# Start of an attention + two-MLP kernel: minima ahead of sums, a fourth early weight split, six unread products

### What does this kernel compute?

```python
# batch 4, heads 8, seq 576, head dim 64; d_model 512, first MLP 2048 wide, second 1536; all float32
out_d = sm_attn(q_d, k_d, v_d)               # pooled by 4 along the sequence
out_up = np.repeat(out_d, factor, axis=2)
mask = np.abs(pos[:, None] - pos[None, :]) < factor
scores = np.where(mask, scale * q @ k.T, -1e9)
out_local = softmax(scores) @ v              # row maximum subtracted, as in sm_attn
x = (out_up + out_local) as (B * S, H * D)   # 2304 x 512
h = x @ w_in
r = np.maximum(h, 0.0)
x = (s * (r * r) + b) @ w_out                # first MLP
return ((x @ w_a) * (x @ w_b)) @ w2          # second MLP
```

### What does the change do?

VectorE does the minima of unit u + 1 ahead of the sums of unit u, and ScalarE the exponentials of unit u + 1 ahead of the copies of unit u. TensorE issues the scores of unit u + 2 ahead of the turns and values of unit u. High halves of four weight blocks, not three, are split ahead of the first slot, the low halves of three at other ticks; the loads and splits of later blocks are counted anew. Six matmuls into bank 3, which nothing reads and which the first up product overwrites, stand ahead of slot 0; they wait for unit 3's turned weights to be copied and for the first block's high half.

```diff
--- before.py
+++ after.py
@@ -33,8 +33,9 @@
 BOOT_TICKS = 34
 TURN_SKEW = 3
 BOOT_SKEW = 5
-BOOT_BLOCK_TICKS = (-13, -8, -2)
-BOOT_BLOCKS = len(BOOT_BLOCK_TICKS)
+BOOT_HI_TICKS = (-13, -8, -4, -3)
+BOOT_LO_TICKS = (-10, -6, -1)
+WARM = 6
 
 GB = 3
 
@@ -472,12 +473,11 @@
             load_vwin(4)
             load_block1(4)
             load_q(5)
-            load_block1(5)
 
             for slot in range(SLOTS):
                 c, f = divmod(slot, F1)
                 if c == 0 and f % 2 == 1:
-                    for block in range(f + 5, min(f + 7, F1)):
+                    for block in range(f + 4, min(f + 6, F1)):
                         load_block1(block)
                 for g in (2 * slot, 2 * slot + 1):
                     for u in range(PAIRS, NU - 1):
@@ -619,8 +619,6 @@
                 mm.then_inc(o_ready, 1)
 
             def attention(g):
-                for u in at_tick(g, 12, 7):
-                    values(u)
                 for u in at_tick(g, 0, -5, TURN_SKEW):
                     if leads(u):
                         turn_k(u)
@@ -628,10 +626,12 @@
                     turn_q(u)
                 for u in at_tick(g, 3, 0):
                     scores(u)
-                for u in at_tick(g, 10, 6):
+                for u in at_tick(g, 13, 6):
                     turn_local(u)
-                for u in at_tick(g, 10, 6):
+                for u in at_tick(g, 13, 6):
                     turn_pooled(u)
+                for u in at_tick(g, 13, 7):
+                    values(u)
 
             def up_matmuls(c, f):
                 past(pe, r_ready, F1 * c + f)
@@ -665,8 +665,16 @@
 
             pe.wait_ge(ident_in, 16)
             pe.wait_ge(kT_clear, 1)
+            def warm():
+
+                pe.wait_ge(ptl_taken, PAIRS)
+                pe.wait_ge(w_hi, 1)
+                for _ in range(WARM):
+                    nc.tensor.matmul(HB[:, 0:HALF], wi(HI, 0, 0), block1(HI, 0)[:, 0:HALF], start=True, stop=True)
+
             for g in range(-BOOT_TICKS, 0):
                 attention(g)
+            warm()
             for slot in range(SLOTS):
                 attention(2 * slot)
                 up_matmuls(*divmod(slot, F1))
@@ -788,14 +796,14 @@
                 nc.scalar.activation(xs(HI, c % 2)[:, p], xf[:, u % 2], ACT.Copy).then_inc(x_hi, 1)
 
             def attention(g):
+                for u in at_tick(g, 6, 2):
+                    exp_local(u)
+                for u in at_tick(g, 6, 3):
+                    exp_pooled(u)
                 for u in at_tick(g, 11, 6):
                     take_local(u)
                 for u in at_tick(g, 11, 6):
                     take_pooled(u)
-                for u in at_tick(g, 6, 2):
-                    exp_local(u)
-                for u in at_tick(g, 8, 3):
-                    exp_pooled(u)
                 for u in at_tick(g, 13, 7):
                     take_up(u)
                 for u in at_tick(g, 14, 8):
@@ -868,8 +876,8 @@
                .then_inc(q_in[0], 16)
             for g in range(-BOOT_TICKS, 0):
                 attention(g)
-                if g in BOOT_BLOCK_TICKS:
-                    split_w_hi(BOOT_BLOCK_TICKS.index(g))
+                if g in BOOT_HI_TICKS:
+                    split_w_hi(BOOT_HI_TICKS.index(g))
             act.wait_ge(sb_in, 32)
             for slot in range(SLOTS):
                 c, f = divmod(slot, F1)
@@ -880,7 +888,7 @@
                 attention(2 * slot + 1)
                 split_g_hi(slot)
                 if c == 0 and f % 2 == 0:
-                    for block in range(f + 3, min(f + 5, F1)):
+                    for block in range(max(f + 2, len(BOOT_HI_TICKS)), min(f + 4, F1)):
                         split_w_hi(block)
                 if c == NCH - 1:
                     for piece in early_pieces(f):
@@ -1005,16 +1013,16 @@
                                         ALU.subtract).then_inc(x_lo, 1)
 
             def attention(g):
+                for u in at_tick(g, 4, 0):
+                    minima(u)
+                for u in at_tick(g, 9, 3):
+                    weigh_local(u)
+                for u in at_tick(g, 9, 4):
+                    weigh_pooled(u)
                 for u in at_tick(g, 14, 7):
                     take_values(u)
                 for u in at_tick(g, 15, 9):
                     split_x_lo(u)
-                for u in at_tick(g, 8, 3):
-                    weigh_local(u)
-                for u in at_tick(g, 9, 4):
-                    weigh_pooled(u)
-                for u in at_tick(g, 4, 0):
-                    minima(u)
                 for u in at_tick(g, 1, -4, TURN_SKEW):
                     if leads(u):
                         sum_k(u)
@@ -1064,14 +1072,14 @@
             dve.wait_ge(mask_in_sem, 32)
             for g in range(-BOOT_TICKS, 0):
                 attention(g)
-                if g in BOOT_BLOCK_TICKS:
-                    split_w_lo(BOOT_BLOCK_TICKS.index(g))
+                if g in BOOT_LO_TICKS:
+                    split_w_lo(BOOT_LO_TICKS.index(g))
             dve.wait_ge(sb_in, 32)
             for slot in range(SLOTS):
                 c, f = divmod(slot, F1)
                 attention(2 * slot)
                 if c == 0 and f % 2 == 1:
-                    for block in range(f + 2, min(f + 4, F1)):
+                    for block in range(max(f + 1, len(BOOT_LO_TICKS)), min(f + 3, F1)):
                         split_w_lo(block)
                 if f == 2 and c > 0:
                     take_acc(c - 1)
```

### What does the profiler show before the change?

One profiled execution on the slowest core, in us unless ns is written; L12 is line 12 of the kernel. 1 busy time (PEld: TensorE's weight loads), 2 busy tenths in 40 slices (PEclk: granted clock), 3 DMA queues, 4 the chain that ended last, 5 costly groups with the idle time before them and its releaser, 6 DMA issues.

```text
span 994.9 us, 18268 instructions
## 1 busy us (share of the span) xinstructions
PE 962.3 (97%) x6896; PEld 899.5 (90%) x6896; DVE 609.9 (61%) x1075; ACT 469.0 (47%) x1112; POOL 195.4 (20%) x228
## 2 busy tenths in 40 slices
PE   6699999999999999999999999999999999999998
PEld 5589999999999999999999989999889998899996
DVE  5778656556656656555637676556765557656552
ACT  4667544545454545454434544344533334543432
POOL 2200211001210011200034072222262222222210
PEclk9699999999999999999999999999999999999999
DMA  8245220111300122101041132222442222322201
GB/s 197 86 142 148 67 68 19 43 48 38 91 20 22 41 73 61 44 18 50 8 152 33 56 127 64 64 72 70 131 133 74 65 64 64 127 65 64 66 30 64
DMA packets 129351, 71.40 MB, mean 72 GB/s; under 512 B 63248, under 2 KB 120304, under 8 KB 129264
## 3 DMA queue, kind: packets, MB, share of 16 engines
q1 hardware_dynamic: 128224, 69.94, 24.5%
q10 hardware_dynamic: 1040, 0.29, 0.1%
HBM read 60.76 MB, written 9.44 MB: 71 GB/s over the span
## 4 chain that ended last, share of the span: by engine, by line
PE 81%; ACT 8%; DVE 6%; issue 3%; DMA 1%; SPq 0%; POOL 0%; ACTq 0%; DVEq 0%
PE bank L704 23%; PE bank L662 18%; PE bank L648 18%; PE bank L720 14%; ACT sml L763 2%; PE bank L561 2%; PE bank L616 1%; PE bank L567 1%; PE bank L599 1%; PE bank L609 1%; ACT smp L754 1%; DVE wx L1119 1%; PE bank L541 1%; DMA out<-y 1%; DVE wx L1028 1%
## 5 line engine op out<-in xcount | busy, mean ns | idle before, releaser
L704 PE MATMUL bank<-wx 128*128 128x384 f32 x1512 | 294.4, 337 | 1.9 <-DVE c L1112 0.8
L704 PEld LDWEIGHTS bank<-wx 128*128 128x128 f32 x1512 | 268.7, 188 | 19.8 <-ACT u L931 1.6
L648 PE MATMUL bank<-wx 128*128 128x288 f32 x1536 | 231.4, 300 | 0.8 <-ACT relu L851 0.8
L662 PE MATMUL bank<-g_hi,wx 128*128 128x288 f32 x1024 | 231.9, 302 | 0.0
L648 PEld LDWEIGHTS bank<-wx 128*128 128x128 f32 x1536 | 212.3, 190 | 4.6 <-ACT relu L851 1.0
L720 PE MATMUL bank<-wx 128*128 128x512 f32 x648 | 181.4, 398 | 3.7 <-DVE wx L1119 3.1
L662 PEld LDWEIGHTS bank<-g_hi,wx 128*128 128x128 f32 x1024 | 171.4, 188 | 3.5
L1163 POOL TENSOR_TENSOR raw<-raw 128x256 f32<-128x256 f32 x144 | 111.6, 796 | 312.8 <-DMA raw<-in_moe_w_out 309.9
L662 PE MATMUL bank<-g_lo,wx 128*128 128x288 f32 x512 | 151.5, 296 | 0.0
L720 PEld LDWEIGHTS bank<-wx 128*128 128x128 f32 x648 | 116.9, 187 | 23.9 <-DVE wx L1119 10.3
L1033 DVE TENSOR_TENSOR wx<-raw,wx 128x768 fp32r<-128x768 f32 x108 | 106.7, 1014 | 40.3 <-ACT wx L833 39.6
(11 more groups left out here) (69 smaller groups left out, 923.7 us busy)
## 6 DMA issues: line engine op xcount, KB each, us to landing
raw<-in_moe_w_b SPq DMA_DIRECT2D x72, 128.0 KB, 2.2
raw<-in_moe_w_a SPq DMA_DIRECT2D x72, 128.0 KB, 2.3
raw<-in_moe_w_out SPq DMA_DIRECT2D x36, 256.0 KB, 2.8
vnat<-in_v SPq DMA_DIRECT2D x32, 144.0 KB
o_transposed<-o_sb SPq DMA_DIRECT2D x8, 576.0 KB, 3.1
o_raw<-o_transposed SPq DMA_DIRECT2D x6, 768.0 KB, 5.3
out<-y SPq DMA_DIRECT2D x18, 256.0 KB, 2.2
natq<-in_q SPq DMA_DIRECT2D x63, 72.0 KB, 2.1
```

The source lines that it names most:

```text
L648: mm = nc.tensor.matmul(HB[:, 0:HALF], wi(w, kd, f), xs(x, c % 2)[:, kd], start=(kd == 0 and j == 0), stop=(kd == KD - 1 and j == 2))
L662: mm = nc.tensor.matmul(ACC[o][:, 0:HALF], wo(w, f, o), g[:, slot % GB, :], start=(f == 0 and j == 0), stop=(f == F1 - 1 and j == 2))
L704: mm = nc.tensor.matmul(dst, left(w, n, a, kd), right(x, i)[:, kd * HC:(kd + 1) * HC], start=(opens and kd == 0 and m == 0), stop=(kd == K ...
```

### How fast was the old version?

| what | value |
|---|---|
| measured, median of 3 | 998.17 us (997.8 to 999.19) |
| profiled execution, its own time | 996.64 us |
| its span | 994.9 us |
| TensorE busy | 962.3 us (97%) |
| VectorE busy | 609.9 us (61%) |
| ScalarE busy | 469.0 us (47%) |
| chain that ended last, share of TensorE | 81% |

### What was expected?

TensorE was taken as full from about 60 us, so kernel time moves by what the start gives up. Terms 2.1 + 1.5 + 2.0 + 1.4 = 7.0 us gave 991.2 us, range 987.3 to 995.0.

### Did it help?

The edit hardly moved the run time (-0.37%).

The changed kernel takes 995.02 us (median of 6 runs, 994.47 to 996.29) where the kernel before takes 998.18 us; the ratio is 0.9963, with a 95% interval of 0.9948 to 0.9979. It is faster by 0.21 to 0.52%. The profiled execution took 995.72 us, its span was 993.9 us.

A forecast was written before the change was run, and what follows sets the result against it.

The forecast's parts named there:

- TensorE is full from 60 us on: From about 60 us TensorE is busy without a break (5.00 of 5.00 us), so kernel time moves by the start's saving.
- 2.1 us from moving the first low half behind unit 3's sum: Before unit 3's sum, VectorE waits 1.84 us, then spends 1.22 us on the low half; moving it saves about 2.1 us.
- 1.5 us from running minima and exponentials ahead: First units: next unit's minima and exponentials run beside this unit's sums and turns; estimated 1.5 us over four units.
- 2.0 us from slot 0 without two high halves: Slot 0, before unit 4's values: two high halves take ScalarE 1.99 us, TensorE is held 2.13 us; about 2.0 us goes.
- 1.4 us from the clock under the first up product: First up product took 3.25 us, the second 1.86 us; six unread products may raise the clock, 1.4 us at most.
- cost nothing unless x comes at once: Ahead of the first up product: the six unread products run while TensorE would wait for unit 3's x, costing nothing otherwise.

### Why was the prediction right in direction and more than twice too large?

The main cause of the gain is the new place of the weight splits. With the loads and splits put back as they were, and the new order and the six products kept, the kernel took 1000.46 us and the ratio to the kernel before rose from 0.9963 to 1.0017: nothing of the gain is left. Of the 5.4 us between the two ratios, 3.63 us are seen at the first down product, and where the others go stays open. With only the low half of the first weight block put back ahead of unit 3's sum, the ratio was 0.9986 and the first down product came at 57.63 us and not at 55.57. The order alone, without the new splits and the unread products, was slower than the kernel before (1.0017, interval 1.0003 to 1.0030). The old order with the new splits and the unread products took 0.9975 of that kernel's time, so most of the gain is there without the new order.

The forecast was 991.2 us, range 987.3 to 995.0, a gain of 7.0 us. Measured were 995.02 us, 0.02 us above the top of the range, a gain of 3.2 us. What it rested on, and its four terms:

- That TensorE is full from 60 us on, and a start that is shorter makes the kernel shorter by as much: this held. The first down product came 3.69 us earlier, the up products of slot 112 still 3.7 us (508.0 and 504.3 us). Behind them, in the second MLP above all, these two profiles give back all but 1.0 us of it; the timed gain is 3.2 us, and what single executions lose there stays open.
- 2.1 us from moving the first low half behind unit 3's sum: the place was right, and the sum of it was not. The sum started 1.14 us earlier (35.13 and 33.99 us), since the exponentials of unit 3 were themselves 0.96 us later in the new order. Then even that was lost: unit 3 was turned 0.70 us later than before, behind unit 2's values. Putting the low half back in the changed kernel cost 2.06 us (0.21 us of it from the start of that profile), but part of this is a wait that only the new order makes: ScalarE reaches the high half later there, and the sum starts at 37.83 us, not at 35.13.
- 1.5 us from running minima and exponentials ahead: this step failed. It allowed for a full VectorE and did not follow the next unit but one round the lists.

  In the first units of the changed kernel the exponentials of unit u + 2 stand on ScalarE behind unit u's x. That x stands on VectorE behind the sums of unit u + 1, and it needs unit u's values, which come from copies that stand on ScalarE behind the exponentials of unit u + 1. So the end of one unit now holds the start of the next but one. Unit 2's exponentials started at 25.84 us and unit 3's at 32.24 us, 6.4 us apart; in the kernel before they started at 25.47 and 31.28 us, 5.8 us apart. Nearly half of that difference is the clock's: TensorE was at the upper level from 24.3 to 31.1 us in the kernel before and at the lower one in the changed kernel, and with the old order and the new splits, at the lower level too, they were 6.07 us apart. With the last steps of units 0 and 1 (copy, values, x) moved behind the exponentials and sums of units 2 and 3, unit 2's exponentials started at 22.90 us and unit 3's x 1.23 us earlier. So it is the place of these steps that holds the next but one unit.

  Two lists close the loop. VectorE's had no gap in the changed kernel, and 0.97 us of it was an operation held by GpSimd; in four other kernels with the new order, where ScalarE was ready 0.77 to 1.02 us before VectorE, the loop took 6.39 to 6.40 us all the same. With GpSimd's sums earlier and holds of 0.20 us at most it took 6.17 us and VectorE idled in it, with TensorE at the lower level.

  With the first two terms taken together, unit 3's x was to come 3.6 us earlier and came 0.17 us earlier. With the new splits and the old order x came 0.94 us later than in the changed kernel, but there a GpSimd operation on the way to it took 1.94 us and not 0.66, beside the moved low half; so not even these 0.94 us are shown to be the order's.
- 2.0 us from slot 0 without two high halves: near. TensorE's wait for unit 4's copies fell from 2.13 to 0.57 us, which is 1.56 us. Putting one high half back moved unit 4's values by 0.78 us, 0.60 us of it from the split.
- 1.4 us from the clock under the first up product: this term was sized on the wrong product. It did take 1.77 us and not 3.25, but the six unread products stood ahead of it (43.45 us) when x was all but there (44.06 us), and without them it ran from 43.63 to 46.88 us against 45.05 to 46.82 us with them. The relu behind it waits for unit 4's exponentials anyway. Without the six products the first down product was 0.20 us later, 0.19 us of which stood at unit 3's x already. That they "cost nothing unless x comes at once" was the exception that came about.

The gain by places, along TensorE: 0.80 us are gained by the start of the second up product (49.22 and 48.42 us), 0.17 us of it at unit 3's x and the rest at unit 4's minima, which waited 0.55 us for their scores before and do not wait now; 1.54 us more by unit 4's values, and 1.35 us more by the first down product, where the third up product took 1.86 us and not 3.25 us. The last is the clock, and it was luck for the forecast, which had no such term: without it the gain at this place is 2.34 us, a third of the 7.0. In the kernel before it fell to 1.2 GHz at 55 us, after TensorE's wait of 2.13 us; in the changed kernel it did not fall after a wait of 0.57 us. But the kernel with the old splits waited 2.12 us at the same place and kept the full clock in its profile, and with block 3's high half back in slot 0 the clock fell after a wait of 1.18 us. So the length of the wait does not settle it in single profiles, and what share of executions has the fall stays open.

### What carries over to other kernels?

A wait on one engine that a change removes is a gain only if the unit arrives earlier at the end of its chain: follow the next unit through every in-order list, not only through the one that looks full. When work is reordered, an operation that stays at its old place can become the new wait, so the places of inserted side work (here a weight split of 1.22 us) must be chosen again after the order is. Products that nothing reads, put in to raise the clock, gained nothing in the profile here: they were still running when the real input was there, and nothing waited for the end of the product that they made shorter. Look for both before adding them.

### What did the runs show that was not expected?

VectorE's low part of x, an operation on two SBUF operands, takes 0.45 us alone and 1.42 us while GpSimd adds the rows of v:

```profile
32.20 1.26 POOL L1146 TENSOR_TENSOR vnat<-vnat 72x512 f32<-72x512 f32 x1
...
32.36 1.42 DVE L1012 TENSOR_TENSOR wx<-xf,wx 128x288 fp32r<-128x288 f32 x1 [0.51 <-ACT wx L796]
...
39.07 0.45 DVE L1012 TENSOR_TENSOR wx<-xf,wx 128x288 fp32r<-128x288 f32 x1
```

In each case it ended some 0.3 us after GpSimd's operation (33.46 and 33.78 us here; 27.08 and 27.40 us one unit earlier). The order put the two on top of each other; in the kernel before the same operation took 0.45 us at 31.69 us, just ahead of one of GpSimd's at 31.75 us. The Trainium skill, SBUF — State Buffer, section Who interferes with whom, says that a VectorE instruction with two SBUF inputs contends with a GpSimd instruction that reads SBUF, and that the order of issue decides which of them blocks the other. The trace agrees: VectorE, the later by 0.16 us, took 0.97 us longer, until GpSimd's end. It happens the other way round too. With the old order and the new splits, GpSimd's normalisation of unit 3's pooled part started 0.15 us after a low half of a weight block on VectorE (36.03 and 35.88 us), and took 1.94 us, where it takes 0.66 us in the changed kernel. Where GpSimd's sums were put earlier, a VectorE scalar operation on 72 x 2 numbers was held in the same way, 1.23 us and not 0.16, and the first down product came 0.92 us later. What the hold cost depends on TensorE's clock: at the lower level the loop through the other engines was only 0.23 us shorter, and where TensorE was at the upper level ScalarE was ready up to 1.02 us before VectorE.

The granted clock is not recorded from the start. In the kernel before, a window from 0 to 24 us shows full clock, yet the six turns of a unit, in order of time, took:

```profile
17.59 1.17 PE L599 MATMUL bank<-ident,sml 96*102 96x96 f32 x6 [0.65 <-ACT qT L747]
...
23.30 1.16 PE L599 MATMUL bank<-ident,sml 96*102 96x96 f32 x6
...
29.12 0.70 PE L599 MATMUL bank<-ident,sml 96*102 96x96 f32 x6 [1.58 <-DVE sml L990]
```

The first record of a raised clock in that execution is at 24.3 us. Where the record has the lower level (1.2 GHz), six such turns took 1.20 us (at 37.02 us), and where it has the upper one (2.4 GHz) 0.66 us (at 50.91 us). So the turns at 17.59 and 23.30 us ran at the lower level. The changed kernel was at the upper level from 10.9 to 14.3 us and from 45.1 us on, the kernel before from 24.3 to 31.1, from 48.2 to 55.0 and from 58.4 us on; two more kernels, whose lists up to 30 us are those of the changed kernel, had it at other times again (from 27.0 to 30.4 us with the order alone, never before 47.8 us with the old splits and the unread products). The Trainium skill, TensorE: Matmul & The Clock Gate, section Part 1: The HAM clock gate, says that the throttled state is the default and that the number of slow matmuls at a kernel's start varies from run to run; the traces agree, with the times above. Comparing single profiles of a start with idle stretches needs this kept in mind: the largest effect of the clock on one mark here was 1.39 us, so a smaller difference between two marks may be the clock's.
